# A convolution-weighted mixing layer and an MLP on one core: ones through TensorE ahead of the first transposes, two tokens of the seventh product on ScalarE, and another order in the second step

## The chip, the core and the metric

One core of a Trainium2 chip runs the whole program. The time is the device time of one execution in microseconds (us), the median of several. Names: TensorE (PE, its weight loads PEld), VectorE (DVE), ScalarE (ACT), GpSimd (POOL), SyncE (SP, which only issues DMAs here).

## The reference

```
w = softmax(weight_gen, over its K = 7 taps)               # weight_gen: 4 x 4096 x 8 heads x 7
out[b, s, head, :] = sum_k w[b, s, head, k] * x_pad[b, s + k, head, :]   # x: 4 x 4096 x 192, 6 zero rows ahead
h = out.reshape(16384, 192) @ w_in                         # 192 x 2048
g = s * relu(h) ** 2 + b
result = g @ w_out                                         # 2048 x 192
```

Everything is float32.

## The kernel before

A partition holds 128 consecutive tokens, and each of the 32 steps (numbered 0 to 31 in the code; "the second step" is number 1) takes 4 tokens of every partition, 512 tokens in all. For a step, VectorE makes the softmax weights (`shift_weights`, `normalise_weights`, with ScalarE's exponential between them) and multiplies and adds the seven taps (`taps`). The sum is brought into the layout with the 192 features on partitions, in steps 0 to 2 by TensorE transposes, later by DMAs. Each float32 operand is split into a rounded part ("hi") and a rest ("lo"), since TensorE multiplies a reduced form of float32; three products of parts stand for one.

Within a step TensorE goes through four groups g of 512 hidden features. `first_product(i, g)` (L991) fills the four PSUM banks `hp`, 18 pairs of matmuls on the two halves of the rows. ScalarE takes `hp` away two banks at a time, a *pair* q of 0 to 7: `relu` (L457), `square` (L461), and for some pairs the rounding `hi_of_g` (L468) or `hi_of_odd_g` (L476). VectorE does the other roundings and all the rests: `split_g` (L736). `second_product(i, g - 1)` (L1028, L1035) then multiplies these by `w_out` into the banks `op`, 32 pairs of matmuls. So TensorE needs relu (i, 2g) and (i, 2g + 1) before it writes the banks of the next group, and the splits of pairs 2g and 2g + 1 before the second product of g. ScalarE's relu in turn waits for the split of the pair two before (`g_lo_ready`).

The order of work on each engine is written out by hand; only semaphores tie the engines together. What is around the change:

- **Start.** VectorE makes the weights of step 0 and then the seven products of taps, k = 6 down to 0, each over 4 tokens, into `first_taps` (L624). Tap k of token t reads row k + t of `x_in`, of which rows 0 to 5 are rows of the partition before (the *halo*). So only k = 6 needs no halo, and VectorE waits for it (`x_halo_loaded`) before k = 5. TensorE adds the products up by transposing them one after the other into `op` (`sum_first_attn`: L910 for the first 128 features, L916 for the rest), 8 matmuls of 64 columns each. After k = 0 ScalarE rounds the sum (`hi_of_attn_a`, L435), and `first_product(0, 0)` starts when this and the rest of the weights `w_in` (`lo_of_w1(0)`, L691 and L692, which needs ScalarE's `hi_of_w1(0)`, L557 and L558) are there.
- **Step 0.** Beside the pairs, ScalarE and VectorE split the weight groups: `hi_of_w1`, `hi_of_wo` (L563) on ScalarE, `lo_of_w1`, `lo_of_wo` on VectorE.
- **Step 1.** `first_output` (L754, L758) writes the result of step 0 on VectorE.

In place: `first_step`, `second_step`, `first_step_taps` of VectorE; `first_step`, `step` of ScalarE; `sum_first_attn` of TensorE; `column_sums` (L1001) multiplies the same `ones` in float32.

Of the kernel before, what the change touches and what calls it, by code (L numbers as in the profile page):

```python
# [29 lines left out]
P = 128  # L30
STEP = 4
N = STEP * P
GROUP = 4
PAIR = 2
# [4 lines left out]
def mix_and_mlp(nc, x, weight_gen, moe_w_in, moe_w_out, moe_s, moe_b, out):  # L39
# [11 lines left out]
    BLOCKS = D // Q  # L51
    BY_PE = 3
    EPS = 1e-9
    DVE_TOK = STEP - 1
    assert B * S == P * TOK and S % TOK == 0 and TOK % (2 * STEP) == 0 and FT == NG * GROUP
    assert NG == 4 and GROUP == 2 * PAIR and 2 * D2 == P and N == 512 and STEP < PAD <= 2 * STEP

# [9 lines left out]
    with ExitStack() as ctx:  # L67
# [68 lines left out]
        out_stored = sem("out_stored")  # L136
        last_stored = sem("last_stored")

        pool_step = sem("pool_step")
        ident_ready = sem("ident_ready")  # L140
        pool_zeroed = sem("pool_zeroed")
        dve_zeroed = sem("dve_zeroed")
# [18 lines left out]
        w_soft_ready = sem("w_soft_ready")  # L161

        tap_ready = sem("tap_ready")
        sum_ready = sem("sum_ready")

        x_blocks_ready = sem("x_blocks_ready")
# [194 lines left out]
        @block.gpsimd  # L361
        def _(pool):


            for q in range(PAIR):
                zero_batch_start(nc.gpsimd, 0, q).then_inc(pool_zeroed, 1)
                pool.wait_ge(pool_zeroed, q + 1)
            nc.gpsimd.memset(ones[:, :], 1.0).then_inc(pool_step, 1)
            pool.wait_ge(pool_step, 1)
            nc.gpsimd.affine_select(out=ident[:, :], in_=ones[:, :], compare_op=ALU.is_equal, fill=0.0,  # L370
                                    base=0, pattern=[[-1, P]], channel_multiplier=1).then_inc(ident_ready, 1)
            pool.wait_ge(ident_ready, 1)

            def sum_wo(c):
                tiles = slice(c * GROUP, (c + 1) * GROUP)
                if c == 0:
                    pool.dma_start(wo_sums[:, :, :], w_out_tiles[:, tiles, :]).then_inc(wo_summed, FETCH)
                    return
                pool.wait_ge(wo_summed, FETCH * c)
                pool.dma_start(wo_sums[:, :, :], w_out_tiles[:, tiles, :], accum_op=ALU.add).then_inc(wo_summed, FETCH)  # L380

            def fold_sums(c, n):
                pool.wait_ge(wo_summed, FETCH * c)
                pool.dma_start(wo_sums[:, 0:n, :], wo_sums[:, n:2 * n, :], accum_op=ALU.add).then_inc(wo_summed, FETCH)

            def add_wo_to_lo(g):
                tiles = slice(g * GROUP, (g + 1) * GROUP)
                pool.wait_ge(wo_neg_ready, 1)
                pool.dma_start(wo[:, tiles, 1, :], w_out_tiles[:, tiles, :], accum_op=ALU.add).then_inc(wo_lo_added, FETCH)

            pool.wait_ge(wo_loaded[0], FETCH)
            sum_wo(0)
            sum_wo(1)
            pool.wait_ge(x_halo_loaded[1], 2 * FETCH)
            for q in range(B):
                zero_batch_start(nc.gpsimd, 1, q).then_inc(pool_zeroed, 1)
                pool.wait_ge(pool_zeroed, PAIR + q + 1)
            sum_wo(2)
            add_wo_to_lo(2)
            sum_wo(3)  # L400
            fold_sums(NG, 2)
            fold_sums(NG + 1, 1)

            def add_sums(i, last=False):

                pool.wait_ge(out_sums_ready, i)
                if last:
                    pool.wait_ge(g_lo_ready, (i + 1) * PAIRS + PAIRS - 2)
                else:
                    pool.wait_ge(tap_ready, K * (i + 3) + 2)  # L410
                nc.gpsimd.tensor_tensor(out_sums[:, :, 0:D], out_sums[:, :, 0:D], out_sums[:, :, D:2 * D],  # L411
                                        ALU.add).then_inc(out_added, 1)
                pool.wait_ge(out_stored, STEP * FETCH * i)
                pool.wait_ge(out_added, i)
                nc.gpsimd.tensor_tensor(out_sb[:, :, :], out_sums[:, :, 0:D], bias[:, :].unsqueeze(1).to_broadcast([P, STEP, D]),  # L415
                                        ALU.add).then_inc(out_ready, 1)

            pool.wait_ge(bias_ready, 1)
            with pool.Fori(1, STEPS - 3) as i:
                add_sums(i)  # L420
            for i in range(STEPS - 3, STEPS - 1):
                add_sums(i, last=True)
# [3 lines left out]
        def _(act):  # L426
# [63 lines left out]
            def first_step():  # L490
                exp_weights(1)
                relu(0, 0, True)
                square(0, 0)
                relu(0, 1, True)
                square(0, 1)
                hi_of_odd_g(1)
                hi_of_w1(2)
                relu(0, 2, True)
                square(0, 2)
                hi_of_g(0, 2, True)  # L500
                relu(0, 3, True)
                hi_of_w1(3)
                square(0, 3)
                hi_of_odd_g(3)
                hi_of_wo(2)
                neg_of_wo(2)
                for q in range(4, PAIRS - 2):
                    relu(0, q, True)
                    square(0, q)
                    if q % 2 == 0:  # L510
                        hi_of_g(0, q)
                    else:
                        hi_of_odd_g(q)
                hi_of_wo(3)
                act.wait_ge(sb_loaded, 2 * FETCH)
                relu(0, PAIRS - 2, True)
                relu(0, PAIRS - 1, True)
                square(0, PAIRS - 2)
                hi_of_g(0, PAIRS - 2)
                square(0, PAIRS - 1)  # L520
                hi_of_attn_a(1)
                hi_of_attn_b(1)

            def step(i, second=False, third=False, weights=True, last=False):
                if second:
                    exp_weights(2)
                else:
                    square(i - 1, PAIRS - 1)
                for q in range(PAIRS - 2):
                    relu(i, q)  # L530
                    square(i, q)
                    if q % 2 == 0:
                        hi_of_g(i, q)
                    if q % 2 == 1 and (second or third and q < 4):
                        hi_of_odd_g(q, i)
                    if q == 1 and not second:
                        evacuate(i - 1)
                    if q == (5 if second else 4) and weights:
                        exp_weights(i + 2)
# [25 lines left out]
            def neg_of_wo(g):  # L565
# [2 lines left out]
                nc.scalar.activation(wo[:, tiles, 1, :], wo[:, tiles, 0, :].bitcast(F32), ACT.Copy,  # L568
                                     scale=-1.0).then_inc(wo_neg_ready, 1)

            hi_of_w1(0)
            hi_of_wo(0)
            hi_of_wo(1)
            hi_of_attn_a(0, first=True)
            first_hi_of_attn_b()
            hi_of_w1(1)
            first_step()
            step(1, second=True)
            step(2, third=True)
# [13 lines left out]
        def _(dve):  # L593
# [21 lines left out]
            def first_step_taps():  # L615

                dve.wait_ge(w_soft_ready, 1)
                dve.wait_ge(x_loaded[0], FETCH)
                for k in reversed(range(K)):
                    if k == K - 2:  # L620
                        dve.wait_ge(x_halo_loaded[0], 2 * B * FETCH)
                        dve.wait_ge(pool_zeroed, PAIR)
                        dve.wait_ge(dve_zeroed, B - PAIR)
                    nc.vector.tensor_tensor(  # L624
                        first_taps[:, k, :, :].rearrange("p t (h g) -> p t h g", h=H),
                        x_in[:, 0, k:k + STEP, :].rearrange("p t (h g) -> p t h g", h=H),
                        w_soft[:, :, :, k].unsqueeze(3).to_broadcast([P, STEP, H, G]),
                        ALU.mult).then_inc(tap_ready, 1)

            def sums_before(i):  # L630
                return (K - 1) * (i - 1)
# [115 lines left out]
            def split_last_pair():  # L747
                dve.wait_ge(g_hi_odd_ready, STEPS * NG)
                nc.vector.tensor_tensor(g_lo[:, 1, PAIR:GROUP, :], r[:, 1, :].rearrange("p (f n) -> p f n", f=PAIR),
                                        g_hi[:, 1, PAIR:GROUP, :].bitcast(F32), ALU.subtract).then_inc(g_lo_ready, 1)  # L750

            def first_output():
                dve.wait_ge(g_used, NG)
                nc.vector.scalar_tensor_tensor(out=out_sums[:, :, 0:D], in0=op[:, :, 0:D], scalar=s_col[:, 0:1],  # L754
# [52 lines left out]
            def second_step():  # L807
# [2 lines left out]
                shift_weights(2)  # L810
                split_g(0, PAIRS - 1)
                normalise_weights(2)
                taps(2, 0, range(0, 1), 2 * FETCH, by_pe=True)
                first_output()
                split_g(1, 0)
                split_g(1, 1, rounded=True)
                taps(2, 0, range(1, 4), 2 * FETCH, by_pe=True)
                split_g(1, 2)
                split_g(1, 3, rounded=True)
                taps(2, 0, range(4, K), 2 * FETCH, by_pe=True)  # L820
# [67 lines left out]
        def _(pe):  # L888
# [16 lines left out]
            def sum_first_attn(k):  # L905
                start, stop = k == K - 1, k == 0
                pe.wait_ge(tap_ready, K - k)
                for t in range(STEP):
                    for h in range(2):
                        last = nc.tensor.matmul(op[:, h, t * D2:(t + 1) * D2], first_taps[rows[h], k, t, 0:P], ident[rows[h], rows[h]],  # L910
                                                start=start and t == 0, stop=stop and t == STEP - 1, is_transpose=True)
# [138 lines left out]
            def step(i, first=False, second=False, by_pe=False, transposes_next=False, parity=0, xT_loads=0):  # L1050
                for g in range(NG):
# [14 lines left out]
                    elif not first:  # L1066
                        second_product(i - 1, NG - 1, half=1 if second else None)

            pe.wait_ge(ident_ready, 1)
            for k in reversed(range(K)):  # L1070
                sum_first_attn(k)
# [31 lines left out]
```

## Time and profile before

| | |
|---|---|
| median of 3 executions | 1141.14 us (1140.88 to 1141.27) |
| the profiled execution | 1140.76 us, of which the span of the profile is 1139.0 us |
| TensorE busy | 1125.6 us (99% of the span) |
| VectorE busy | 916.5 us (80%) |
| ScalarE busy | 721.9 us (63%) |
| GpSimd busy | 123.4 us (11%) |

All times below are microseconds from the start of the span. Rows of a timeline give the start, the time taken, engine, line, operation and tiles, the number of instructions merged, and in brackets how long the engine was idle before and for whom. Matmuls overlap in the engine: the distance from start to start tells their pace, not their duration.

### The profile page before, as it was taken

The page shows a single profiled execution, that of the slowest core. Times are in us where ns is not written, and L with a number is a line of the kernel's source. Part 1 is how long each engine was busy: PE and PEld are TensorE (multiplying, and loading weights), DVE is VectorE, ACT ScalarE, POOL GpSimd, SP SyncE. Part 2 cuts the span into 40 slices and gives each one's busy share as a digit, 9 for nine tenths or more (in the row PEclk, how much of TensorE's full clock was granted, in tenths as well). Part 3 has the DMA queues.
Part 4 walks back from the last instruction along what each step waited for, and adds up shares of the span by engine and source line. Part 5 has one row for each costly group of instructions (what it writes and reads, how often), then busy time and mean ns, then how long its engine had stood idle before and what let it go on. Part 6 is the DMA issues. An engine that isn't in the chain of part 4 may idle for free.

```text
span 1139.0 us, 31522 instructions
## 1 busy us (share of the span) xinstructions
PE 1125.6 (99%) x12940; PEld 1117.1 (98%) x12940; DVE 916.5 (80%) x1101; ACT 721.9 (63%) x733; POOL 123.4 (11%) x79
## 2 busy tenths in 40 slices
PE   6999999999999999999999999999999999999998
PEld 5999999999999999999999999999999999999998
DVE  8889787778877788877888777888778887778834
ACT  6777665566566666665665666666656666666663
POOL 2100111110111101111001111011110011110111
PEclk9999999999999999999999999999999999999999
DMA  9412324333234243343332442433433334424121
GB/s 254 92 54 64 83 91 118 90 91 105 75 106 117 71 110 80 89 117 87 94 97 77 111 117 67 115 78 91 117 82 99 84 87 115 117 64 116 36 58 29
DMA packets 97416, 106.73 MB, mean 94 GB/s; under 512 B 7186, under 2 KB 77729, under 8 KB 97389
## 3 DMA queue, kind: packets, MB, share of 16 engines
q1 hardware_dynamic: 94437, 103.61, 34.9%
q0 software_dynamic: 2512, 2.26, 1.3%
q10 hardware_dynamic: 440, 0.47, 0.2%
q8 instruction: 20, 0.33, 0.1%
q14 instruction: 7, 0.06, 0.0%
HBM read 70.63 MB, written 35.39 MB: 93 GB/s over the span
## 4 chain that ended last, share of the span: by engine, by line
PE 95%; DVE 0%; issue 0%; DVEq 0%
PE hp L991 45%; PE op L1028 35%; PE op L1035 16%; DVE scratch L774 0%; DVE g_lo L736 0%; DVE scratch L770 0%; DVE attn_b L668 0%; DVE wo L699 0%; PE hp L1001 0%; PE hp L894 0%; PE hp L900 0%; DVE scratch L667 0%; DVEq L767 0%
## 5 line engine op out<-in xcount | busy, mean ns | idle before, releaser
L1028 PE MATMUL op<-wo,g_hi 64*128 64x384 f32 x4096 | 600.9, 356 | 0.4 <-DVE g_lo L736 0.3
L1035 PE MATMUL op<-wo,g_lo 64*128 64x192 f32 x4096 | 585.1, 247 | 0.0
L457 ACT ACTIVATE scratch<-hp 128x1024 f32<-128x1024 f32 x255 | 256.6, 1019 | 375.7 <-PE hp L991 374.3
L1035 PEld LDWEIGHTS op<-wo,g_lo 64*128 64x128 f32 x4096 | 493.9, 188 | 0.3
L1028 PEld LDWEIGHTS op<-wo,g_hi 64*128 64x128 f32 x4096 | 486.7, 184 | 1.4 <-issue 0.4
L736 DVE TENSOR_TENSOR g_lo<-scratch,g_hi 128x1024 fp32r<-128x1024 f32 x255 | 324.3, 1272 | 188.8 <-ACT g_hi L468 182.6
L991 PE MATMUL hp<-xT1s,w_hi 64*128 64x512 f32 x2048 | 345.8, 390 | 0.6 <-ACT xT1s L435 0.4
L461 ACT ACTIVATE scratch<-scratch 128x1024 f32<-128x1024 f32 x255 | 270.1, 1059 | 6.1
L991 PE MATMUL hp<-xT1s,w_lo 64*128 64x512 f32 x1024 | 227.7, 391 | 0.0
L991 PEld LDWEIGHTS hp<-xT1s,w_hi 64*128 64x128 f32 x2048 | 223.7, 184 | 4.0 <-PE hp L991 0.9
L649 DVE TENSOR_TENSOR tap<-x_in,w_soft 128x768 f32<-128x768 f32 x186 | 177.5, 955 | 3.2
L664 DVE TENSOR_TENSOR acc<-acc,tap 128x768 f32<-128x768 f32 x184 | 175.2, 952 | 1.2
L991 PE MATMUL hp<-xT2s,w_hi 64*128 64x512 f32 x1024 | 172.5, 389 | 0.0
L411 POOL TENSOR_TENSOR scratch<-scratch 128x768 f32<-128x768 f32 x30 | 55.5, 1850 | 965.6 <-DVE tap L649 905.9
L468 ACT ACTIVATE g_hi<-scratch 128x1024 fp32r<-128x1024 f32 x127 | 134.8, 1061 | 10.4
L991 PEld LDWEIGHTS hp<-xT1s,w_lo 64*128 64x128 f32 x1024 | 121.9, 185 | 1.2
L991 PEld LDWEIGHTS hp<-xT2s,w_hi 64*128 64x128 f32 x1024 | 119.9, 184 | 1.5 <-DVE xT2s L711 0.2
L991 PE MATMUL hp<-xT2s,w_lo 64*128 64x512 f32 x512 | 113.8, 391 | 0.0
L729 DVE CAST g_hi<-scratch 128x1024 fp32r<-128x1024 f32 x119 | 81.6, 685 | 2.7 <-PE op L1035 2.7
L991 PEld LDWEIGHTS hp<-xT2s,w_lo 64*128 64x128 f32 x512 | 60.8, 184 | 0.6
L415 POOL TENSOR_TENSOR scratch<-scratch,bias 128x768 f32<-128x768 f32 x30 | 55.6, 1853 | 4.3
L488 ACT ACTIVATE scratch<-op,s_col 128x1536 f32<-128x1536 f32 x30 | 46.0, 1532 | 0.1
(68 smaller groups left out, 270.7 us busy)
## 6 DMA issues: line engine op xcount, KB each, us to landing
x_in<-in_x SPq DMA_DIRECT2D x30, 960.0 KB, 4.9
x_bounce<-x_parts SPq DMA_DIRECT2D x116, 192.0 KB, 3.6
xT1s<-x_bounce SPq DMA_DIRECT2D x29, 512.0 KB, 3.8
xT2s<-x_bounce SPq DMA_DIRECT2D x58, 256.0 KB, 4.9
out<-scratch SPq DMA_DIRECT2D x124, 96.0 KB, 1.8
w_in<-in_weight_gen SPq DMA_DIRECT2D x32, 112.0 KB, 2.0
wo_raw<-in_moe_w_out SPq DMA_DIRECT2D x4, 384.0 KB, 6.8
wo_sums<-in_moe_w_out POOLq DMA_DIRECT2D x4, 384.0 KB, 7.8
```

The costliest lines, as they stand in the source:

```text
L411: nc.gpsimd.tensor_tensor(out_sums[:, :, 0:D], out_sums[:, :, 0:D], out_sums[:, :, D:2 * D], ALU.add).then_inc(out_added, 1)
L415: nc.gpsimd.tensor_tensor(out_sb[:, :, :], out_sums[:, :, 0:D], bias[:, :].unsqueeze(1).to_broadcast([P, STEP, D]), ALU.add).then_inc(out_ ...
L457: nc.scalar.activation(r[:, b, :], hp[:, PAIR * b:PAIR * (b + 1), :], ACT.Relu).then_inc(relu_done, 1)
L461: nc.scalar.activation(r[:, q % 2, :], r[:, q % 2, :], ACT.Square).then_inc(square_done, 1)
L468: nc.scalar.activation(g_hi[:, q // 2 % 2, 0:PAIR, :], r[:, 0, :].rearrange("p (f n) -> p f n", f=PAIR), ACT.Copy).then_inc(g_hi_even_read ...
L649: nc.vector.tensor_tensor(product.rearrange("p t (h g) -> p t h g", h=H), x_in[:, parity, k:k + STEP, :].rearrange("p t (h g) -> p t h g", ...
L664: nc.vector.tensor_tensor(acc[:, :, :], acc[:, :, :], tap[:, k % 2, :, :], ALU.add).then_inc(sum_ready, 1)
L729: nc.vector.tensor_copy(g_hi[:, buf, tiles, :], pair).then_inc(g_hi_odd_ready, 1)
L736: nc.vector.tensor_tensor(g_lo[:, buf, tiles, :], pair, g_hi[:, buf, tiles, :].bitcast(F32), ALU.subtract).then_inc(g_lo_ready, 1)
L991: mm = nc.tensor.matmul(hp[:, j, :], w, xt, start=start, stop=stop)
L1028: nc.tensor.matmul(op[:, t, 0:2 * D], g_hi[rows[h], g % 2, j, t * P:(t + 1) * P], wo[rows[h], k, :, :].rearrange("p a d -> p (a d)"), star ...
L1035: mm = nc.tensor.matmul(op[:, t, 0:D], g_lo[rows[h], g % 2, j, t * P:(t + 1) * P], wo[rows[h], k, 0, :], start=False, stop=(k == FT - 1 an ...
```

## The change

- **TensorE** first multiplies a tile of ones by itself, 14 pairs of float32 matmuls with 128 columns into `hp` (`warm_up`), whose results nobody reads. **GpSimd** makes the ones before it zeroes rows of `x_in`, not after.
- **VectorE** makes of the product k = 0 only two tokens; **ScalarE** makes the other two, 16 activations of 24 columns with a weight per partition as their scale. TensorE waits for both before it adds k = 0. VectorE also makes tokens 1 to 3 of k = 5 ahead of its wait for the halo, and token 0 behind it.
- **ScalarE** rounds the two first groups of `w_out` later: group 0 after `hi_of_w1(1)`, group 1 in the first step after `hi_of_odd_g(1)`.
- **In step 1** ScalarE does the relu and square of pair 1 right after those of pair 0 and no longer rounds pair 0; VectorE rounds it (`round_g`), ahead of `first_output`, and makes the first product of taps of step 2 behind the splits of pairs 0 and 1, not ahead of `first_output`.

```diff
@@ gpsimd
+            nc.gpsimd.memset(ones[:, :], 1.0).then_inc(ones_ready, 1)
             for q in range(PAIR):
                 zero_batch_start(nc.gpsimd, 0, q).then_inc(pool_zeroed, 1)
                 pool.wait_ge(pool_zeroed, q + 1)
-            nc.gpsimd.memset(ones[:, :], 1.0).then_inc(pool_step, 1)
-            pool.wait_ge(pool_step, 1)
+            pool.wait_ge(ones_ready, 1)
@@ scalar, first_step
                 hi_of_odd_g(1)
+                hi_of_wo(1)
                 hi_of_w1(2)
@@ scalar, step
                 if second:
                     exp_weights(2)
+                    relu(i, 0)
+                    square(i, 0)
+                    relu(i, 1)
+                    square(i, 1)
+                    hi_of_odd_g(1, i)
                 else:
                     square(i - 1, PAIRS - 1)
-                for q in range(PAIRS - 2):
+                for q in range(PAIR if second else 0, PAIRS - 2):
@@ scalar, start (ACT_TOK = 2, STEP = 4)
+            def first_products():
+                act.wait_ge(w_soft_ready, 1)
+                act.wait_ge(x_halo_loaded[0], 2 * B * FETCH)
+                act.wait_ge(pool_zeroed, PAIR)
+                act.wait_ge(dve_zeroed, B - PAIR)
+                for t in range(STEP - ACT_TOK, STEP):
+                    for h in range(H):
+                        last = nc.scalar.activation(first_taps[:, 0, t, h * G:(h + 1) * G], x_in[:, 0, t, h * G:(h + 1) * G], ACT.Copy,
+                                                    scale=w_soft[:, t, h, 0:1])
+                last.then_inc(act_tap_ready, 1)
+
+            first_products()
             hi_of_w1(0)
-            hi_of_wo(0)
-            hi_of_wo(1)
             hi_of_attn_a(0, first=True)
             first_hi_of_attn_b()
             hi_of_w1(1)
+            hi_of_wo(0)
             first_step()
@@ vector, first_step_taps (products(k, first, n): tap k of n tokens)
+                products(K - 1, 0, STEP).then_inc(tap_ready, 1)
+                products(K - 2, 1, STEP - 1)
+                dve.wait_ge(x_halo_loaded[0], 2 * B * FETCH)
...
+                products(K - 2, 0, 1).then_inc(tap_ready, 1)
+                for k in reversed(range(1, K - 2)):
+                    products(k, 0, STEP).then_inc(tap_ready, 1)
+                products(0, 0, STEP - ACT_TOK).then_inc(tap_ready, 1)
@@ vector, second_step
                 normalise_weights(2)
-                taps(2, 0, range(0, 1), 2 * FETCH, by_pe=True)
+                round_g(1, 0)
                 first_output()
                 split_g(1, 0)
                 split_g(1, 1, rounded=True)
-                taps(2, 0, range(1, 4), 2 * FETCH, by_pe=True)
+                taps(2, 0, range(0, 4), 2 * FETCH, by_pe=True)
@@ tensor (WARM_UP = 14)
+                if k == 0:
+                    pe.wait_ge(act_tap_ready, 1)
...
+                pe.wait_ge(ones_ready, 1)
+                for n in range(WARM_UP):
+                    for h in range(2):
+                        nc.tensor.matmul(hp[:, 2 + h, 0:P], ones[rows[h], :], ones[rows[h], :], start=True, stop=True)
```

The instructions of ScalarE from its first exponential to the first relu, before (`w_hi` and `w_raw` are the rounded and raw `w_in`, `wo` the parts of `w_out`, `first_taps` lies in `scratch`):

```order
L431 ACTIVATE w_exp<-w_exp 128x224
L557 ACTIVATE w_hi<-w_raw 128x512
L558 ACTIVATE w_hi<-w_raw 128x256
L563 ACTIVATE wo<-wo_raw 128x4x192 x2
L435 ACTIVATE xT1s<-op 128x512
```

and after, where the lines are higher by 2 to 8:

```order
L433 ACTIVATE w_exp<-w_exp 128x224
L586 ACTIVATE scratch<-x_in,w_soft 128x24 x16
L565 ACTIVATE w_hi<-w_raw 128x512
L566 ACTIVATE w_hi<-w_raw 128x256
L437 ACTIVATE xT1s<-op 128x512
L449 ACTIVATE xT2s<-op 64x512
L451 ACTIVATE xT2s<-xT2s 64x512
L565 ACTIVATE w_hi<-w_raw 128x512
L566 ACTIVATE w_hi<-w_raw 128x256
L571 ACTIVATE wo<-wo_raw 128x4x192
```

The rounding of `w_in` now stands behind the 16 products, and one rounding of `w_out` behind that of the second group of `w_in`. The other stands further on, in step 0, between the rounding of pair 1 and that of `w_in`'s third group:

```order
L463 ACTIVATE scratch<-scratch 128x1024
L478 ACTIVATE g_hi<-scratch 128x1024
L571 ACTIVATE wo<-wo_raw 128x4x192
L565 ACTIVATE w_hi<-w_raw 128x512
L566 ACTIVATE w_hi<-w_raw 128x256
L459 ACTIVATE scratch<-hp 128x1024
```

so that it is ahead of the relu of pair 2 (the last row). VectorE in step 1, from the weights of step 2 on, before:

```order
L611 TENSOR_TENSOR w_soft<-w_exp,w_rec 128x224
L649 TENSOR_TENSOR acc<-x_in,w_soft 128x768
L754 SCALAR_TENSOR_TENSOR scratch<-op,s_col,bias 128x4x192
L758 SCALAR_TENSOR_TENSOR scratch<-op,s_col,scratch 128x768
L736 TENSOR_TENSOR g_lo<-scratch,g_hi 128x1024 x2
L649 TENSOR_TENSOR tap<-x_in,w_soft 128x768 x2
```

and after:

```order
L630 TENSOR_TENSOR w_soft<-w_exp,w_rec 128x224
L780 CAST g_hi<-scratch 128x1024
L785 SCALAR_TENSOR_TENSOR scratch<-op,s_col,bias 128x4x192
L789 SCALAR_TENSOR_TENSOR scratch<-op,s_col,scratch 128x768
L761 TENSOR_TENSOR g_lo<-scratch,g_hi 128x1024 x2
L674 TENSOR_TENSOR acc<-x_in,w_soft 128x768
```

The rounding has come in ahead of the output of step 0, and the first product of taps has moved behind the two splits.

## Rows read from the trace of the kernel before

**Rows 1.** Busy time by stretch: stretch, its length, then each engine's busy time.

```profile
14.50:40.00 25.50, 25.33 (x260) 21.27 (x262) 23.35 (x32) 23.67 (x29) 6.76 (x8) 1.00 0.86 193
...
115.00:1115.00 1000.00, 1000.00 (x11471) 1000.00 (x11469) 805.02 (x953) 629.87 (x629) 106.12 (x58) 1.00 0.36 93
```

**Rows 2.** Timeline of TensorE's matmuls, 7 to 17 us.

```profile
9.02 0.69 PE L910 MATMUL op<-ident,scratch 64*128 64x64 f32 x8 [0.57 <-DVE scratch L624]
...
12.53 0.42 PE L910 MATMUL op<-ident,scratch 64*128 64x64 f32 x8
...
13.36 0.47 PE L910 MATMUL op<-ident,scratch 64*128 64x64 f32 x8 [0.15 <-DVE scratch L624]
...
14.51 0.50 PE L991 MATMUL hp<-xT1s,w_hi 64*128 64x512 f32 x2 [0.43 <-ACT xT1s L435]
```

**Rows 3.** Timeline of VectorE, 6 to 17 us.

```profile
6.22 0.96 DVE L624 TENSOR_TENSOR scratch<-x_in,w_soft 128x768 f32<-128x768 f32 x1
8.00 5.30 DVE L624 TENSOR_TENSOR scratch<-x_in,w_soft 128x768 f32<-128x768 f32 x6 [0.82 <-DMA x_in<-in_x]
13.22 0.68 DVE L691 TENSOR_TENSOR w_lo<-w_raw,w_hi 128x512 fp32r<-128x512 f32 x1
13.83 0.42 DVE L692 TENSOR_TENSOR w_lo<-w_raw,w_hi 128x256 fp32r<-128x256 f32 x1
```

**Rows 4.** Timeline of ScalarE, 8 to 18.5 us.

```profile
9.42 0.63 ACT L557 ACTIVATE w_hi<-w_raw 128x512 fp32r<-128x512 f32 x1 [4.68 <-DMA w_raw<-in_moe_w_in]
9.96 0.40 ACT L558 ACTIVATE w_hi<-w_raw 128x256 fp32r<-128x256 f32 x1
...
13.86 0.60 ACT L435 ACTIVATE xT1s<-op 128x512 fp32r<-128x512 f32 x1 [1.41 <-PE op L910]
...
17.99 1.03 ACT L457 ACTIVATE scratch<-hp 128x1024 f32<-128x1024 f32 x1 [0.36 <-PE hp L991]
```

**Rows 5.** The page's costliest groups: shapes, count, busy us, mean ns, idle before.

```profile
L457 ACT ACTIVATE scratch<-hp 128x1024 f32<-128x1024 f32 x255 | 256.6, 1019 | 375.7 <-PE hp L991 374.3
...
L729 DVE CAST g_hi<-scratch 128x1024 fp32r<-128x1024 f32 x119 | 81.6, 685 | 2.7 <-PE op L1035 2.7
...
L488 ACT ACTIVATE scratch<-op,s_col 128x1536 f32<-128x1536 f32 x30 | 46.0, 1532 | 0.1
```

**Rows 6.** Timeline of TensorE around the float32 product of the ones in step 1.

```profile
49.30 0.51 PE L1001 MATMUL hp<-wo_sums,ones 64*128 64x192 f32 x3
...
50.12 0.42 PE L991 MATMUL hp<-xT1s,w_lo 64*128 64x512 f32 x2
```

**Rows 7.** Timeline of ScalarE in step 0, 22 to 32 us.

```profile
29.85 1.06 ACT L476 ACTIVATE g_hi<-scratch 128x1024 fp32r<-128x1024 f32 x1
30.82 0.83 ACT L563 ACTIVATE wo<-wo_raw 128x768 fp32r<-128x768 f32 x1
```

**Rows 8.** Timeline of VectorE, 30.5 to 47.5 us: first and last of 16 rows, none idle over 0.1.

```profile
31.02 1.23 DVE L736 TENSOR_TENSOR g_lo<-scratch,g_hi 128x1024 fp32r<-128x1024 f32 x1 [0.86 <-ACT g_hi L476]
...
45.60 1.22 DVE L736 TENSOR_TENSOR g_lo<-scratch,g_hi 128x1024 fp32r<-128x1024 f32 x1
```

**Rows 9.** Timeline of TensorE, 40 to 64 us: the rows with more than the usual distance.

```profile
46.96 0.44 PE L1028 MATMUL op<-wo,g_hi 64*128 64x384 f32 x2 [0.30 <-DVE g_lo L736]
...
57.51 0.74 PE L991 MATMUL hp<-xT1s,w_hi 64*128 64x512 f32 x4
...
61.06 0.44 PE L1028 MATMUL op<-wo,g_hi 64*128 64x384 f32 x2
```

**Rows 10.** Timeline of ScalarE, 53 to 60 us.

```profile
55.49 1.06 ACT L468 ACTIVATE g_hi<-scratch 128x1024 fp32r<-128x1024 f32 x1
56.45 1.01 ACT L457 ACTIVATE scratch<-hp 128x1024 f32<-128x1024 f32 x1
```

**Rows 11.** Timeline of VectorE, 50 to 61.5 us.

```profile
56.29 1.02 DVE L754 SCALAR_TENSOR_TENSOR scratch<-op,s_col,bias 128x768 f32<-128x768 f32 x1 [0.63 <-PE op L1035]
...
59.78 1.23 DVE L736 TENSOR_TENSOR g_lo<-scratch,g_hi 128x1024 fp32r<-128x1024 f32 x1 [0.29 <-ACT g_hi L476]
```

More of the change, by code:

```diff
@@ L53, in mix_and_mlp @@
     EPS = 1e-9
-    DVE_TOK = STEP - 1
+    ACT_TOK = 2
+    WARM_UP = 14
     assert B * S == P * TOK and S % TOK == 0 and TOK % (2 * STEP) == 0 and FT == NG * GROUP
@@ L137, in mix_and_mlp @@
         last_stored = sem("last_stored")
-        pool_step = sem("pool_step")
+        ones_ready = sem("ones_ready")
         ident_ready = sem("ident_ready")
@@ L163, in mix_and_mlp @@
         tap_ready = sem("tap_ready")
+        act_tap_ready = sem("act_tap_ready")
         sum_ready = sem("sum_ready")
@@ L618, in first_step_taps, with products @@
                 dve.wait_ge(x_loaded[0], FETCH)
[L619 to L628, printed above, removed]
+                def products(k, first, n):
+                    return nc.vector.tensor_tensor(
+                        first_taps[:, k, first:first + n, :].rearrange("p t (h g) -> p t h g", h=H),
+                        x_in[:, 0, k + first:k + first + n, :].rearrange("p t (h g) -> p t h g", h=H),
+                        w_soft[:, first:first + n, :, k].unsqueeze(3).to_broadcast([P, n, H, G]),
+                        ALU.mult)
+                products(K - 1, 0, STEP).then_inc(tap_ready, 1)
+                products(K - 2, 1, STEP - 1)
+                dve.wait_ge(x_halo_loaded[0], 2 * B * FETCH)
+                dve.wait_ge(pool_zeroed, PAIR)
+                dve.wait_ge(dve_zeroed, B - PAIR)
+                products(K - 2, 0, 1).then_inc(tap_ready, 1)
+                for k in reversed(range(1, K - 2)):
+                    products(k, 0, STEP).then_inc(tap_ready, 1)
+                products(0, 0, STEP - ACT_TOK).then_inc(tap_ready, 1)
             def sums_before(i):
@@ L750, in split_last_pair, with round_g @@
                                         g_hi[:, 1, PAIR:GROUP, :].bitcast(F32), ALU.subtract).then_inc(g_lo_ready, 1)
+            def round_g(i, q):
+                dve.wait_ge(square_done, i * PAIRS + q + 1)
+                dve.wait_ge(g_used, i * NG + q // 2 - 1)
+                nc.vector.tensor_copy(g_hi[:, q // 2 % 2, 0:PAIR, :], r[:, 0, :].rearrange("p (f n) -> p f n", f=PAIR)
+                                      ).then_inc(g_hi_even_ready, 1)
             def first_output():
@@ L1067, in step, with warm_up @@
                         second_product(i - 1, NG - 1, half=1 if second else None)
+            def warm_up():
+                pe.wait_ge(ones_ready, 1)
+                for n in range(WARM_UP):
+                    for h in range(2):
+                        nc.tensor.matmul(hp[:, 2 + h, 0:P], ones[rows[h], :], ones[rows[h], :], start=True, stop=True)
+            warm_up()
             pe.wait_ge(ident_ready, 1)
```

## The prediction

> **What bounds the kernel.** I read the busy time by stretch first, then TensorE's timeline for the places where it stands, then the timelines of the two engines it waits for. From 115 to 1115 us TensorE is busy for 1000.00 of 1000 us [rows 1]: no part of this change reaches into that stretch, so all that it can win or lose is won or lost before about 65 us and then carried to the end unaltered. What can be had there: the first product of step 0 starts at 14.51 [rows 2], and after it TensorE's start-to-start distances are the usual ones but for a few places. The three that matter here are 46.96, 57.51 and 61.06 [rows 9].
>
> Two facts decide. First, before 14.51 the pace is VectorE's, not TensorE's: product k = 6 at 6.22, idle for the halo until 8.00, six products end at 13.30 [rows 3], and TensorE starts its last group at 13.36 [rows 2]. Second, between 14.5 and 40 us ScalarE is busy for 23.67 of 25.5 us [rows 1], and nearly all that it lacks lies before its relu at 17.99 [rows 4]. From there to 39 us it has no gap. At 31.02 VectorE waited 0.86 us for ScalarE's rounding of 29.85 to 30.91 (pair 3), and from there VectorE goes on, never idle for over 0.1 us, until its split of pair 6 ends at 46.82 [rows 7, 8]. TensorE waits for just that split and goes on at 46.96, 0.30 us late [rows 9]. So the time at which step 1 can start is set by a chain that begins with the first relu: ScalarE to 30.91, VectorE to 46.82. TensorE has only 0.30 us less slack than it.
>
> **The start.** VectorE's six products of 768 columns take 5.30 us, (5.30 - 0.95) / 5 = 0.87 from start to start. 0.68 for 512 columns and 0.42 for 256 [rows 3] give about 0.26 per 256 columns, so 576 columns are 0.20 less than 768, 384 are 0.40 less, and 192 are 0.60 less. Tokens 1 to 3 of k = 5 take 0.67 from 7.09, inside the wait for the halo. Then come, from 8.00, 0.27 for token 0, four whole products to 11.75, and two tokens of k = 0 that end at 12.30. Before: 13.30. VectorE's part is **1.0 us** earlier.
>
> ScalarE's part: 16 activations of 24 columns with a pointer as scale. No row has one. Without a pointer 256 columns take 0.40 and 512 take 0.63, and the second begins 0.09 before the first ends [rows 4]; at 0.83 to 0.90 ns a column, 24 columns take 0.19 to 0.21. The pointer: 1536 columns from PSUM with one take 1532 ns, 1024 without take 1019 [rows 5], so 512 columns more and the pointer cost 513 ns, of which 425 to 460 are columns and 50 to 90 the pointer. So 0.24 to 0.30 each, and with the overlap 0.15 to 0.21 from start to start. The bounds: 0.13 (all of the pointer hidden), and 0.31 (no overlap). I take 0.21, the dearer end of the reading. From 8.02 on, 16 x 0.21 = 3.4 us end at 11.5, ahead of VectorE's 12.30. Behind them stands `hi_of_w1(0)`, which moves from 9.42 to 11.4 and ends 0.94 later, at 12.4 [rows 4]; VectorE's `lo_of_w1(0)`, 1.03 us [rows 3], then runs from 12.4 to 13.5. The transposes of k = 0 start at 12.36, at the fast clock ScalarE's rounding ends at 13.46, and TensorE could start at 13.51. The two conditions fall together: start at about 13.6, a lead of **0.9 to 1.0 us** at the first relu, which the rest after the sum (another VectorE chain) shares.
>
> The Trainium skill (ScalarE: Activation LUTs, What ACT_TABLE_LOAD costs) gives 186 ns + 0.833 ns a column, about 93 ns for each pointer and as much overlap: an estimate of 0.206 us for ours. No run here shows it yet; by it the weights would be ready slightly ahead of the transposes, and the start would be at 13.51.
>
> The warm-up. The ones are ready where GpSimd's first memset was, near 1.1. At 49.30 one float32 pair of 192 columns and two pairs of 0.233 take 0.82 [rows 6], so it takes 0.35, and 128 columns 0.24 at 2.4 GHz, twice that at 1.2. Fourteen pairs take 6.6 us if all are slow, to 7.7, which would delay the first group by 0.4 and is made up while TensorE waits for the halo. Before, TensorE worked with no gap from 9.02 and its groups of 8 matmuls went from 0.69 to 0.42 us at 12.53 [rows 2]: 3.5 us. With the same delay the clock is up at about 4.6 and the ones end at 6.1. What is it worth? While it waits for a product every 0.87 us, nothing. For k = 0 it matters, since its products come only 0.47 us after those of k = 1: slow, TensorE would lag and hand over the sum some 0.5 us later. So the warm-up does not add to the 1.0; it keeps it.
>
> **Step 0, where the lead goes.** ScalarE had done both roundings of `w_out` in idle time. Now the first fills the gap ahead of the exponential of step 1 and just fits. The second stands in the gapless stretch ahead of pair 2's relu: 0.83 - 0.09 = **0.75 us** [rows 7]. From pair 2 on ScalarE leads by 0.95 - 0.75 = 0.20 us. The rounding at 29.85 comes at 29.65, VectorE's split at 30.8, its gapless stretch ends at 46.6, and TensorE goes on at 46.76 instead of 46.96. TensorE itself arrives 0.95 earlier, so its idle of 0.30 there becomes about **1.05 us**. Net gain: **0.20**. Bounds: nothing is left if the lead is 0.75 or less; 0.95 + 0.30 = 1.25 if I have ScalarE's chain wrong.
>
> **Step 1.** Relu of pair 1 ran at 56.45 behind pair 0's rounding, 0.96 us from start to start [rows 10]; TensorE needed it at 57.51, where 18 pairs of matmuls took 0.14 more than 18 x 0.233. It will be ready 0.96 earlier. At 61.06 TensorE waited for VectorE's split of pair 1 (59.78 to 61.01, itself 0.29 late for ScalarE's rounding [rows 11]); the distances there add up to 0.19 more than usual. The rounding now comes 0.96 earlier and the split directly behind that of pair 0. VectorE gets the cast, 0.69 [rows 5], once pair 0 is squared, in place of the 0.87 product and the idle of 0.63 [rows 11]; first output as before. Both stalls go: 0.14 + 0.19 = **0.33 us**. The product comes later: 0.87 more, 0.5 less, ahead of the splits of pairs 2 to 5. Those splits ended over a microsecond before their use, so nothing new is late. Bound: 0 to 0.33.
>
> **The sum**: 0.20 + 0.33 = 0.53 us. Against the profiled execution of 1140.76 this is 1140.2; the median of the runs is 0.4 above that execution, and so I say **1140.6**. Its own range is 1140.2 to 1141.1. A measurement of this kernel tells a change from none at some 0.2%, 2.3 us: even the whole of the lead and every stall together would not reach that.
>
> **The rivals.**
> - *The short activations hold up the start* (the other side). Same place, no overlap: 16 x 0.31 end at 12.9, the weights' rounding at 13.9, the rest at 14.9, TensorE starts at 15.0, 0.5 late. With 0.75 and less 0.33: +0.9, **1142.0**. The point where all gain is gone is 0.25 us an activation. For: no row has one so short; rounding of `w_in` is now queued behind them. Against: the 0.09 of overlap.
> - *The clock falls back.* Before, it stayed up over idle times of 0.43 us only [rows 2]. Now TensorE is idle for about 1.1 us before the first group and about 0.35 of each 0.87 after. If it is at 1.2 GHz again by the last groups, the sum is 0.5 later, and the first product runs at half pace for as long as before, 3.5 us, losing 1.75: -0.95 + 0.5 + 1.75 + 0.75 - 0.33, +1.7, **1142.8**. The Trainium skill (TensorE: Matmul & The Clock Gate, HAM oscillation) warns of just this, a clock that falls again when the engine idles between bursts; no run here shows it yet.
> - *The warm-up doesn't raise the clock early*, so the change does not do what it says: k = 0 is slow, lead 0.45, -0.45 + 0.75 - 0.33, about **1141.1**.
> - *The lead survives step 0*, because somewhere in ScalarE's chain there is room: -1.25 - 0.33, **1139.6**. Against it: no gap in 20 us of its timeline.
>
> **Chances.** Forecast 0.58, short activations 0.12, clock falls back 0.08, no early clock 0.10, lead survives 0.08, and 0.04 for something of 2.3 us or more that no row shows, such as the loading of code. All the named cases lie within 0.2%, so faster is 0.04, same 0.93, slower 0.03. The range reaches over the lead surviving and the short activations: 1139.5 to 1142.1.
>
> **What would show it.** Right: 16 activations in about 3.4 us, last transposes from 12.4, first matmul of the product at 13.5 to 13.6, first relu near 17.05, pair 2's relu at 23.75, a wait of about 1 us for VectorE before 46.76, no stalls at 57.3 and 60.8. Wrong: a first relu later than 17.3, groups of 8 transposes that take 0.69 after 8 us, or a wait at 46 us of under 0.8.

## The result, and the profile after

The changed kernel takes 1182.42 us (1179.28 to 1184.94, five runs) where the kernel before takes 1141.14: a ratio of 1.0358, 95% interval 1.0339 to 1.0378. It is 41 us slower; forecast were 1140.6 us and no change that can be told. The profiled execution is 1179.28 us, of which 1177.6 are the span.

First the busy time by stretch of the kernel after, with a pass of TensorE's loop as a stretch of its own (columns as in [rows 1]):

```profile
14.50:40.00 25.50, 25.36 (x264) 21.30 (x262) 22.62 (x32) 24.51 (x31) 6.41 (x8) 1.00 0.89 196
...
115.00:300.00 185.00, 180.59 (x2066) 170.48 (x2065) 146.77 (x174) 112.51 (x113) 20.76 (x12) 1.00 0.36 93
300.00:500.00 200.00, 193.55 (x2196) 177.19 (x2194) 159.40 (x188) 121.56 (x121) 18.50 (x10) 0.99 0.35 92
```

TensorE is no longer busy all the time in the stretch where nothing was to change: 193.55 of 200 us, against 1000.00 of 1000 [rows 1]. The table of waits of the kernel after says for what (engine, line, releaser: us in total, times, longest):

```profile
PEld hp L1024 <- issue: 32.9, 19, 2.7
PE hp L1024 <- issue: 28.2, 13, 2.4
```

and the timeline of TensorE where the loop (L1075 before) comes round for the first time:

```profile
187.39 0.30 PE L1068 MATMUL op<-wo,g_lo 64*128 64x192 f32 x2
189.94 0.73 PE L1024 MATMUL hp<-xT1s,w_hi 64*128 64x512 f32 x4 [2.24 <-issue]
```

Before, the same place had no gap:

```profile
187.54 0.30 PE L1035 MATMUL op<-wo,g_lo 64*128 64x192 f32 x2
187.63 0.70 PE L991 MATMUL hp<-xT1s,w_hi 64*128 64x512 f32 x4
```

"Issue" is a wait for nothing that the profile shows as a releaser: no engine, no transfer of data. It comes 13 times, and the loop of 14 passes jumps back 13 times. From the end of one pass to the next it was 69.76 us before, to the hundredth in every pass; now it is 72.03 to 73.70, on average 72.74. 13 x 2.98 = 38.7 us, practically all of the 38.6 by which the span grew.

What TensorE waits for stands in part 3 of the page, in a queue that my prediction did not look at. Its columns are packets, MB, share of the engines' time. Of the kernel before:

```profile
q8 instruction: 20, 0.33, 0.1%
```

and after:

```profile
q8 instruction: 137, 2.24, 0.8%
```

117 packets more, which is 13 x 9. Asked for a single pass (183 to 256 us), the same view has `q8 instruction: 9, 0.15, 0.9%` after and no such queue before. Every packet is 16,384 bytes. TensorE's loop is **loaded from memory again in each pass**; before, it was loaded once and stayed.

The difference shows before the first jump. In the first pass of the kernel before (116.5 to 186.3 us) the view has `q8 instruction: 6, 0.10, 0.7%`, in that of the kernel after (116.3 to 186.2) `q8 instruction: 7, 0.11, 0.7%`: one load more falls between the loop's start and its end.

The start and the first two steps did nearly what was forecast. TensorE after, with what answers to [rows 2, 9]:

```profile
1.09 5.22 PE L1107 MATMUL hp<-ones 64*128 64x128 f32 x56 [1.09 <-POOL ones L367]
7.44 0.46 PE L943 MATMUL op<-ident,scratch 64*128 64x64 f32 x8 [1.13 <-DVE scratch L639]
...
12.91 0.41 PE L943 MATMUL op<-ident,scratch 64*128 64x64 f32 x8
...
14.01 0.50 PE L1024 MATMUL hp<-xT1s,w_hi 64*128 64x512 f32 x2 [0.45 <-ACT xT1s L437]
...
47.19 0.44 PE L1061 MATMUL op<-wo,g_hi 64*128 64x384 f32 x2 [1.02 <-DVE g_lo L761]
```

VectorE and ScalarE after, for [rows 3, 4]:

```profile
8.47 4.30 DVE L639 TENSOR_TENSOR scratch<-x_in,w_soft 128x192 f32<-128x192 f32 x6 [0.50 <-DMA x_in<-in_x]
```

```profile
8.52 3.40 ACT L586 ACTIVATE scratch<-x_in,w_soft 128x24 f32<-128x24 f32 x16 [3.72 <-DMA x_in<-in_x]
11.81 0.62 ACT L565 ACTIVATE w_hi<-w_raw 128x512 fp32r<-128x512 f32 x1
...
17.50 1.02 ACT L459 ACTIVATE scratch<-hp 128x1024 f32<-128x1024 f32 x1 [0.28 <-PE hp L1024]
...
24.18 1.01 ACT L459 ACTIVATE scratch<-hp 128x1024 f32<-128x1024 f32 x1
```

The halo landed at 8.47, not 8.00. In the profiled executions of this study VectorE went on with it between 7.96 and 8.96 us, whatever the kernel, and everything to about 47 us moves with it. So below, times of the start are counted from there.

### The profile page after: what moved, and what is told of

The parts are those of the page before. It is cut to its first block, busy times and chain, and to the rows that moved or that the text cites. A ratio compares the mean times of both kernels' runs of the same rounds, so it can differ in the third digit from the quotient of the medians.

```text
span 1177.6 us, 31655 instructions
## 1 busy us (share of the span) xinstructions
PE 1139.8 (97%) x12996; PEld 1069.2 (91%) x12996; DVE 919.2 (78%) x1103; ACT 723.7 (61%) x748; POOL 122.8 (10%) x79
## 4 chain that ended last, share of the span: by engine, by line
PE 93%; issue 2%; DVE 0%; DVEq 0%
PE hp L1024 45%; PE op L1061 33%; PE op L1068 15%; DVE scratch L805 0%; DVE scratch L801 0%; DVE g_lo L761 0%; DVE wo L724 0%; PE hp L1034 0%; PE hp L925 0%; DVE scratch L692 0%; PE hp L931 0%; DVE attn_b L693 0%; DVEq L798 0%
## 5 line engine op out<-in xcount | busy, mean ns | idle before, releaser
L1068 PE MATMUL op<-wo,g_lo 64*128 64x192 f32 x4096 | 542.4, 247 | 0.0
L1068 PEld LDWEIGHTS op<-wo,g_lo 64*128 64x128 f32 x4096 | 423.9, 188 | 3.4
L1061 PEld LDWEIGHTS op<-wo,g_hi 64*128 64x128 f32 x4096 | 416.6, 184 | 5.0 <-issue 1.1
L1024 PE MATMUL hp<-xT1s,w_hi 64*128 64x512 f32 x2048 | 332.2, 394 | 28.8 <-issue 28.2
L1024 PEld LDWEIGHTS hp<-xT1s,w_hi 64*128 64x128 f32 x2048 | 198.7, 187 | 54.6 <-issue 31.2
L1024 PE MATMUL hp<-xT1s,w_lo 64*128 64x512 f32 x1024 | 211.7, 394 | 0.0
L1024 PEld LDWEIGHTS hp<-xT2s,w_hi 64*128 64x128 f32 x1024 | 105.4, 187 | 14.7 <-DVE xT2s L736 0.2
L1024 PEld LDWEIGHTS hp<-xT1s,w_lo 64*128 64x128 f32 x1024 | 104.9, 186 | 14.6 <-issue 1.8
L1024 PE MATMUL hp<-xT2s,w_lo 64*128 64x512 f32 x512 | 106.9, 398 | 0.0
L1024 PEld LDWEIGHTS hp<-xT2s,w_lo 64*128 64x128 f32 x512 | 52.8, 187 | 7.0
```

Source lines behind the costliest of these rows:

```text
L1024: mm = nc.tensor.matmul(hp[:, j, :], w, xt, start=start, stop=stop)
L1061: nc.tensor.matmul(op[:, t, 0:2 * D], g_hi[rows[h], g % 2, j, t * P:(t + 1) * P], wo[rows[h], k, :, :].rearrange("p a d -> p (a d)"), star ...
L1068: mm = nc.tensor.matmul(op[:, t, 0:D], g_lo[rows[h], g % 2, j, t * P:(t + 1) * P], wo[rows[h], k, 0, :], start=False, stop=(k == FT - 1 an ...
```

## The experiments

Three theories. **A**: where the loop lies in the blocks of code decides. A pass has 1,648 records in the trace (800 matmuls and as many weight loads among them; the rest are TensorE's register, semaphore and branch instructions), and in the kernel before the first 16 loads come 253 records apart on average, so a pass is about six and a half blocks. Shifted, it touches one more. **B**: the work of the ones at the start disturbs something later. **C**: the other order in step 1 brings the later steps out of phase. Each pair of ones is 8 records (float32 matmuls show as two each, with two weight loads).

### 10, 30 and no pairs of ones; the ones alone

```diff
-    WARM_UP = 14
+    WARM_UP = 10        # and 30, and 0
```

> The changed kernel with 10 pairs of ones in place of 14 (32 records of weight loads and matmuls fewer ahead of TensorE's loop, of 112). Theory A, code loading: with the ones in front, the code of TensorE's loop lies in one block of 16 KB more than before (a loop pass has 1,648 records and a block holds 256), it no longer stays in the memory of the engine's code, and 9 blocks are loaded again in each of 13 repeats, about 3.0 us each. With 80 records in front instead of 112 it should stay: instruction queue at about 20 packets, 1141 us (1140.3 to 1141.6). Theory B, the ones themselves (their work early disturbs what comes after): 10/14 of the loss is left, 1170. Theory C, the other order in step 1 brings the later steps out of phase: nothing changes, 1180 to 1185.

> The changed kernel with 30 pairs of ones: 240 records in front, twice the work of the ones, almost a whole block of 256. Theory A: the loop begins early in the next block, again lies in as few blocks as before and stays loaded: about 20 or 21 packets, 1141 to 1142 us (the 16 pairs more take about 3.4 us and delay the first transposes, which is made up by k = 1). Theory B: the loss doubles, above 1200. Theory C: 1180 to 1185.

> The changed kernel with no ones at all; everything else as changed. Theory A: about 20 packets, and the start as in my prediction's rival without an early clock: the clock goes up near 12.5 us, the sum of the taps comes up to 0.5 us later than with ones, so 1141.0 to 1141.6. Theory B: the same. Theory C: 1180 to 1185.

The fourth run adds to the kernel before only the 14 pairs and the earlier memset.

> The kernel before with the 14 pairs of ones (and GpSimd's memset of them moved ahead) and nothing else of the change. Theory A: the same 112 records stand in front of the loop, so 137 packets on the instruction queue and 1180 to 1185 us. Theory B: the same. Theory C: 1141. And since the taps are as before, nothing is gained at the start in any theory: first matmul of the product at about 14.5.

| run | records added ahead of the loop | us | ratio to before (95%) | packets | of these in the first pass | from pass to pass |
|---|---|---|---|---|---|---|
| no ones | 0 | 1140.62 | 0.9997 (0.9987 to 1.0007) | 20 | 6 | 69.76 |
| 10 pairs | 80 | 1193.6 | 1.0469 (1.0438 to 1.05) | 137 | 7 | 73.73 |
| 30 pairs | 240 | 1141.05 | 1.0001 (0.9991 to 1.0011) | 21 | 6 | 69.76 |
| 14 pairs alone | 112 | 1180.56 | 1.0342 (1.0325 to 1.0359) | 137 | 7 | 72.88 |

Theory C falls: with no ones, the other orders cost nothing, and the ones alone have the whole loss. Theory B falls: 30 pairs cost nothing, 10 cost more than 14. Theory A stands, but my number for it missed in the first run: I had placed the edge above 80 records, and 80 are already too many.

### The ones behind the loop, and instructions without work ahead of it

For the fifth run the call of `warm_up` moves:

```diff
-            warm_up()
             pe.wait_ge(ident_ready, 1)
...
             second_product(STEPS - 1, NG - 1, last=True)
+            warm_up()
```

> The changed kernel with its 14 pairs of ones at the very end of TensorE's program, behind the loop, not at its start. The same number of instructions, but none of them in front of the loop. Theory A (where the loop lies in the blocks of code): 20 or 21 packets on the instruction queue, 1141 to 1144 us (the ones lie beside VectorE's last output). Theory A' (the length of TensorE's program as a whole): 137 packets, 1180.

The sixth is the kernel before with this in `column_sums`, step 1:

```diff
+                for n in range(14):
+                    for h in range(2):
+                        nc.tensor.matmul(hp[:, 2 + h, PAIR * P:PAIR * P + 1], ones[rows[h], :], ones[rows[h], 0:1], start=True, stop=True)
```

> The kernel before with 28 more float32 matmuls, of one column each, just ahead of the column sums in step 1: the same 112 records of weight loads and matmuls as the 14 pairs of ones, but next to no work, and not at the start. Theory A: 137 packets, 1180 to 1187 us, with TensorE idle for over 2 us at each repeat of the loop. Theory B (the ones' work at the start): 1141 to 1144.

Behind the loop: 1140.78 us, 0.9997 (0.9987 to 1.0007), 20 packets, though the program is as long as the changed one. Small ones in step 1: 1188.02 us (two executions, 1 us above what I expected), 1.0411 (1.0392 to 1.043), 137 packets, and this in its table of waits:

```profile
PE hp L991 <- issue: 30.3, 13, 2.6
```

So neither the length of the program nor the work of the instructions nor their time decides, only how many of them stand ahead of the loop.

### Where the bad stretch begins and ends

> The changed kernel with 6 pairs of ones, 48 records in front of the loop: between the good 32 and the bad 80. Either outcome is possible; it narrows the place at which the bad stretch begins. Good: 20 packets and about 1140.6 us; bad: 137 and 1175 to 1195. Nothing in between.

> The changed kernel with 18 pairs of ones, 144 records in front of the loop. A pass of the loop is 6.45 blocks of 256 records long, so if it is loaded again wherever it touches 8 blocks and not where it touches 7, a stretch of about 115 starting places is bad and the next 140 are good. The bad stretch begins between 32 records (4 wide pairs, good) and 80 (10 pairs, bad), so it ends between 147 and 195: 144 is bad, 137 packets and 1175 to 1195 us. A rule by which only the direction of the start counts, or the parity of anything, would leave this open.

> The changed kernel with 25 pairs of ones, 200 records in front of the loop. By the same count the bad stretch has ended at 195 at the latest: about 20 or 21 packets and 1140.5 to 1142 us. If the loop were loaded again whenever it starts later than some place until a whole block has been filled (256 records), this would be bad, 1175 or more.

6 pairs: 1140.69 us, 0.9997 (0.9987 to 1.0007), 20 packets. 18 pairs: 1208.36 us (two executions), 1.059 (1.057 to 1.0609), 137 packets; the packets are as expected, the time is 13 us above the range I gave. 25 pairs: 1140.39 us, 0.9994 (0.9984 to 1.0004), 21 packets. With the others: 0, 32 (below), 48 records good, 80, 112, 144 bad, 200, 240 good. The bad stretch begins after 48 and ends before 200, as it must if the loop may touch 7 blocks and not 8: 1,648 records are 6.44 blocks of 256 (the 6.45 above counts four too many), and by that count 0.44 of a block, about 112 records, is bad.

The traces show the same without that count. In all five runs with 137 packets seven loads start between the loop's start and the first jump back; in all nine with 20 or 21 packets there are six. In the five the seventh starts at record 4,259 to 4,265 of TensorE's program. The kernel before jumps back at record 4,193, so some 70 more ahead of it bring that load in front of the jump: between the 48 that were good and the 80 that were bad.

The Trainium skill (Runtime: NRT & Kernel Launch, Instruction fetch mechanics) gives the memory of TensorE's code as 128 KiB, refilled in blocks of 16 KiB or 256 instructions while the block before is executed. An estimate from these figures is eight blocks: seven of the loop and one that is loaded ahead would fit, eight and one would not. The 9 packets in each pass agree with this, but no run here measures the size of that memory. The same section says that a taken branch whose target lies outside a window of two pages must load it first; the kernel before jumps back over six blocks with no load and no gap, so here the measurement decides against that.

The price of a bad place is not constant: 2.98, 3.97 and 5.29 us a pass at 112, 80 and 144 records. With 18 pairs TensorE stands twice in each pass (a line of its table of waits):

```profile
PE hp L1024 <- issue: 37.6, 26, 2.3
```

and its mean granted clock is 0.973, against 0.993 with 14 pairs and 0.999 or more in the good runs. After 189.40 its pairs of matmuls go at half pace, 0.43 us apart for 0.23:

```profile
189.40 1.17 PE L1024 MATMUL hp<-xT1s,w_hi 64*128 64x512 f32 x4 [2.06 <-issue]
190.35 0.64 PE L1024 MATMUL hp<-xT1s,w_lo 64*128 64x512 f32 x2
190.78 1.07 PE L1024 MATMUL hp<-xT2s,w_hi 64*128 64x512 f32 x4
```

So a part of the price is the clock, at 1.2 GHz for a while after some of the gaps. In the changed kernel 28.2 of the 38.7 us are the 13 gaps themselves. The granted clock is down after four of them, 13.6 us in all, of which at most half, 7 us, is lost. Where the other 3 to 4 us go, and why the place within the bad stretch matters, was not tried.

### The same ones in fewer instructions, and both roundings early

The seventh run has 4 pairs of 512 columns for 14 of 128:

```diff
-                for n in range(WARM_UP):
-                        nc.tensor.matmul(hp[:, 2 + h, 0:P], ones[rows[h], :], ones[rows[h], :], ...)
+                for n in range(4):
+                        nc.tensor.matmul(hp[:, 2 + h, :], ones[rows[h], :], ones[rows[h], :].unsqueeze(1).to_broadcast([D2, 4, P]), ...)
```

> The changed kernel with the same amount of ones in a quarter of the instructions: 4 pairs of 512 columns for 14 of 128, so 32 records in front of the loop, not 112. Theory A: the loop began with less than 80 records to spare (10 pairs of 128 columns were too many), so 32 may fit; if so 20 or 21 packets and 1140.6 us (0.5 us under before, less up to 0.5 where the halo lands later), if not 137 packets and 1180 or more. First transposes at 7.4, clock up before them, first matmul of the product near 13.6 to 14.0.

1140.35 us (11 runs), ratio 0.9994 (0.9985 to 1.0003), 20 packets: the loss is gone with the ones' work kept. The eighth has this besides:

```diff
             hi_of_w1(0)
+            hi_of_wo(0)
             hi_of_attn_a(0, first=True)
             first_hi_of_attn_b()
             hi_of_w1(1)
-            hi_of_wo(0)
+            hi_of_wo(1)
...
                 hi_of_odd_g(1)
-                hi_of_wo(1)
```

> As the run with 4 wide pairs of ones, and ScalarE rounds w_out's group 0 between the rounding of w_in's group 0 and that of the taps' sum (it was idle for 0.62 us there), and group 1 after w_in's group 1, so that nothing is put into its gapless stretch of step 0. If that stretch ate the lead of the start, as the profile after the change shows, relu of pair 2 comes 0.7 us earlier than in the run with 4 wide pairs, TensorE goes on at 46.3 to 46.5 where it did at 47.19, and the time is 0.6 to 0.75 us shorter, near 1139.9. If something else bounds step 0, no difference. Code: as the run with 4 wide pairs.

**1139.74 us** (11 runs), ratio 0.9989 (0.998 to 0.9998): the one version here whose interval lies below 1, if barely. Its ScalarE and TensorE:

```profile
12.18 0.83 ACT L570 ACTIVATE wo<-wo_raw 128x768 fp32r<-128x768 f32 x1
12.91 0.58 ACT L437 ACTIVATE xT1s<-op 128x512 fp32r<-128x512 f32 x1
...
22.98 1.01 ACT L459 ACTIVATE scratch<-hp 128x1024 f32<-128x1024 f32 x1
```

```profile
45.99 0.44 PE L1061 MATMUL op<-wo,g_hi 64*128 64x384 f32 x2 [0.31 <-DVE g_lo L761]
```

From the landing of the halo (8.00 here, 8.89 in the run with wide ones alone) TensorE goes on in step 0 after 37.99, not 38.72, and its wait is 0.31, not 1.02. The 0.73 us are the rounding that had stood in ScalarE's gapless stretch; the medians differ by 0.61.

### Step 1 in the old order

In ScalarE's `step` and VectorE's `second_step` the lines of the change are undone, on top of the eighth run.

> The run with 4 wide pairs of ones and both roundings of w_out early, but with step 1 in the order of the kernel before (ScalarE's relu, square and rounding of pair 0 before those of pair 1, the first product of taps ahead of the output). My prediction put 0.33 us on that order: TensorE's two stalls, the distances near 57 and near 60.5 us, should be back, 0.14 and 0.19 us, and the time 0.33 us above the run with the new order, about 1140.1. If the order gives nothing, 1139.7.

1140.02 us, ratio 0.9992 (0.9982 to 1.0001): 0.28 above the run with the new order. The long distances are back. Old order:

```profile
56.59 0.44 PE L1019 MATMUL hp<-xT2s,w_lo 64*128 64x512 f32 x2
56.87 0.74 PE L1019 MATMUL hp<-xT1s,w_hi 64*128 64x512 f32 x4
57.44 0.39 PE L1019 MATMUL hp<-xT1s,w_lo 64*128 64x512 f32 x2
```

New order, the eighth run, same three:

```profile
56.29 0.39 PE L1024 MATMUL hp<-xT2s,w_lo 64*128 64x512 f32 x2
56.52 0.62 PE L1024 MATMUL hp<-xT1s,w_hi 64*128 64x512 f32 x4
56.98 0.40 PE L1024 MATMUL hp<-xT1s,w_lo 64*128 64x512 f32 x2
```

0.85 us from the first to the third, against 0.69.

## Why the prediction was wrong

**The step that failed is its first:** "no part of this change reaches into that stretch, so all that it can win or lose is won or lost before about 65 us and then carried to the end unaltered". TensorE's busy time in the stretch was read rightly; that nothing could reach it was concluded from the edits' places. But 112 instructions ahead of a loop move the loop, and whether it stays loaded hangs on where it lies. I costed the ones by their time only (they were the one part that I priced at nothing) and never by their number. "The loading of code" stood among the 0.04 left over, without place or price. Both were to be had: the page of the kernel before had 20 packets of 16 KB on its instruction queue for a program that runs 14 passes, so the loop was being kept; its length against a block was one count away; and the section of the Trainium skill named above had the size of what keeps it (beside a rule of two pages that would have told otherwise).

The rest, point by point; times from the landing of the halo, before and after.

| term | forecast | measured |
|---|---|---|
| 16 short activations | 3.4 us, 0.21 each | 3.40 |
| rounding of the taps' sum (13.86, now 13.36) | 1.0 earlier | 5.86 to 4.89: 0.97 |
| first relu (17.99, 17.50) | 0.9 to 1.0 earlier | 9.99 to 9.03: 0.96 |
| relu of pair 2 (23.95, 24.18) | 0.20 earlier | 15.95 to 15.71: 0.24 |
| TensorE goes on in step 0 (46.96, 47.19) | 0.20 earlier, after about 1.05 idle | 38.96 to 38.72: 0.24, idle 1.02 |
| step 1 (to 61.06, to 60.99) | 0.33 | 14.10 to 13.80: 0.30; by the times 0.28 |

- **The start and ScalarE's chain** were right, and the eighth run shows the cause: with the rounding out of the gapless stretch, the 0.73 us come back. The estimate from the Trainium skill's figures for such an activation (ScalarE: Activation LUTs, What ACT_TABLE_LOAD costs), 0.206 us from start to start, agrees with 3.40 for sixteen (15 x 0.206 + 0.30 = 3.39). The rival in which they hold up the start is out.
- **The ones** were worth less than I put on keeping the lead. With them TensorE goes on 38.72 after the halo; with none ahead of the transposes 39.02 in the third run (47.98 and 8.96) and 38.83 in the fifth (47.42 and 8.59). That is 0.11 to 0.30 us, where I had said some 0.5 for the sum. With 6 pairs the transposes turned fast only from 12.12 on, in time for those of k = 0 at 12.66, and nothing was lost: 38.72 (46.94 and 8.22).
- **The clock** did in this execution what was forecast: the groups of transposes took 0.41 to 0.47 us throughout, so it neither stayed low nor fell back. But the rival in which it falls back is real. It happened in two other runs, with 14 pairs alone (granted clock 0.50 from 9.3 to 12.6 us, after an idle time of 1.12 us, where 1.13 left it up here) and with 10 pairs:

```profile
7.46 0.47 PE L943 MATMUL op<-ident,scratch 64*128 64x64 f32 x8 [2.26 <-DVE scratch L639]
...
8.86 0.69 PE L943 MATMUL op<-ident,scratch 64*128 64x64 f32 x8 [0.57 <-DVE scratch L639]
```

```profile
7.90:14.70 6.80, 5.97 (x107) 5.59 (x103) 5.57 (x10) 4.98 (x20) 0.94 (x1) 0.50 1.10 319
```

With 10 pairs TensorE goes on 39.30 after the halo (47.75 and 8.45): 0.58 us later than with the clock up, and more than the whole lead of 0.24. I had priced the late sum at 0.5, which is right, and a first product at half pace at 1.75, which did not come: it began at 14.57 and the clock was up again by 14.8. With 14 pairs alone nothing was lost (first matmul of the product 6.52 after the halo, 6.51 before). What decides whether the clock falls back in these pauses no run shows.

- **The halo** I had taken to land at 8.00 always. It landed 0.47 later in this execution, which hid the 0.24 in the plain times.
- **The sum**, without the code: 0.24 + 0.30 = 0.54 us for 0.53 forecast. The versions of the change whose loop stays loaded took 1140.35 (wide ones), 1140.39 (25 pairs) and 1140.69 (6 pairs), for 1140.6 forecast. Each is within the error of the kernel before.
- **"Lead survives step 0"** needed room in ScalarE's chain; there is none (idle 1.02).

## What to carry to other kernels

Count the instructions ahead of a long loop as well as their time: if the loop nearly fills what an engine holds of its code, a hundred free instructions ahead of it can cost per pass, and a hundred more can cure it. The sign is in the page, the packets of the instruction queue against the passes of the loop, and a wait for "issue" at the jump back. Padding, wider instructions or work moved behind the loop cure it, but every later edit ahead of the loop must be counted again.

An operation moved out of idle time into an engine's gapless stretch costs its whole length to whoever waits at that stretch's end; here it ate three quarters of the lead that the rest of the change had made.

## What the runs showed of the hardware that I had not expected

- TensorE's program comes in packets of 16,384 bytes. In these 14 runs a loop of 1,648 records stays loaded or is loaded anew in every pass (9 packets), with nothing between: 69.76 us a pass, or 72.7 to 75.0 on average.
- The sign turns twice over 240 records: 0 to 48 good, 80 to 144 bad, 200 and 240 good.
- The granted clock falls after a gap of 2 to 3 us within otherwise dense work in some passes and not in others (mean clock 0.993, 0.985, 0.973 in three runs). In the start it stayed up over 1.13 us of idle in one run and fell after 1.12 us in another.
